# Attention with both heads of a query block as one step: thresholds on ScalarE, another order of ScalarE's work, weight rounding on GpSimd

### What does this kernel compute?

```python
# q, k, v: 4 x 8 heads x 576 x 64
scores = q @ k.T / 8
thresh = scores.max(-1) - tau
scores = where(scores >= thresh, scores, -1e9)
attn = exp(scores - scores.max(-1))
attn = attn / (attn.sum(-1) + 1e-9)
x = merge_heads(attn @ v)                       # 4 x 576 x 512
u = x + ((x.T @ U) @ V).T                       # mixing over tokens, rank 32
x = u + relu(u @ w_ch1) @ w_ch2                 # 512 -> 2048 -> 512
gate = sigmoid(causal_conv5(x, conv_w))         # per channel, 5 taps
out = (gate * (x @ w_val)) @ w_out
```

### What was edited?

One turn now handles units `2i` and `2i + 1`, both heads of one query block, on all engines. The two thresholds of a turn are one operation of ScalarE (Identity with scale -1 and the offset as bias) where they were one of VectorE. ScalarE's order within a turn changes: the spread of the inverse sums comes before the second exponential, the copy of the second half of the transposes after it. Rounding `w1` (the `hi` part) goes from ScalarE's copy to a multiplication by one on GpSimd, just before the `lo` part. The values' product of step m goes to banks of scores two units off, and waits for one unit of weights less. The end of the stage has one step less outside the loop.

```diff
-LAST_TURNS = STEPS - 3
+LAST_TURNS = STEPS - 2
...
     def col_of(n):
-        return (n + 1) % 6
+        return n % 6
...
     def value_bank(m):
-        return 2 * ((2 * m + 1) % 3) if m < LAST_TURNS else O_BANK
+        return 2 * (2 * m % 3) if m < LAST_TURNS - 1 else O_BANK
... weigh_values
         if m < LAST_TURNS:
-            pe.wait_ge(probs_done, 2 * m + 5)
+            pe.wait_ge(probs_done, 2 * m + 4)
... gpsimd
-        def w1_low(c):
-            until(pool, w1_hi_done, c + 1)
+        def split_w1(c):
             cols = slice(c * DM, (c + 1) * DM)
+            pool.wait_ge(w1_in, 16 * (c + 1))
+            nc.gpsimd.tensor_tensor(w1_hi[:, cols], stage[:], one[:].broadcast_to([P, DM]), ALU.mult
+                                    ).then_inc(w1_hi_done, 1)
+            pool.wait_ge(w1_hi_done, c + 1)
             nc.gpsimd.tensor_tensor(w1_lo[:, cols], stage[:], w1_hi[:, cols].bitcast(F32),
                                     ALU.subtract).then_inc(w1_lo_done, 1)
... tensor
             until(pe, probs_done, n - 2)
-            if a:
+            if not a:
                 until(pe, o_evac, n // 2 - 2)
...
-        for i in range(2, STEPS - 1):
-            turn_second(i - 2)
-            score_rows(2 * i + 1)
-            score_rows(2 * i + 2)
-            turn_first(i - 1)
-            weigh_values(pe, i - 2)
+        for i in range(LAST_TURNS):
+            if i > 0:
+                turn_second(i - 1)
+            score_rows(2 * i + 2)
+            score_rows(2 * i + 3)
+            turn_first(i)
+            if i > 0:
+                weigh_values(pe, i - 1)
... scalar
+        def threshold(first, last):
+            cols = slice(col_of(first), col_of(last) + 1)
+            act.wait_ge(max_done, last + 1)
+            nc.scalar.activation(thresh[:, cols], neg_max[:, cols], ACT.Identity, scale=-1.0,
+                                 bias=neg_offset[:]).then_inc(thr_done, 1)
...
         for i in range(STEPS - 1):
+            exponent(2 * i)
+            threshold(2 * i, 2 * i + 1)
             if i > 0:
-                guard_sums(i - 1)
-            if i > 1:
-                evac_second(i - 2)
+                spread_inverse(i - 1)
             exponent(2 * i + 1)
             if i > 0:
-                evac_first(i - 1)
-                spread_inverse(i - 1)
-            if i % QB == QB - 1:
-                w1_high(i // QB)
-            exponent(2 * i + 2)
+                evac_second(i - 1)
+            guard_sums(i)
+            if i < LAST_TURNS:
+                evac_first(i)
... vector
         for i in range(STEPS - 1):
-            maximum(2 * i + 1)
+            maximum(2 * i)
             if i > 0:
                 reciprocal_sums(i - 1)
-            maximum(2 * i + 2)
-            threshold(2 * i + 1, 2 * i + 2)
-            weights(2 * i + 1)
+            maximum(2 * i + 1)
             if i > 1:
                 normalise(dve, i - 2)
-            weights(2 * i + 2)
+            weights(2 * i)
+            weights(2 * i + 1)
```

More of the change, by code:

```diff
@@ L296, in work @@
                     until(pool, split_ready, hd - 2)
-                    w1_low(p - 2)
+                    split_w1(p - 2)
                     until(pool, w1_lo_done, p - 1)
@@ L326, in gpsimd @@
         pool.wait_ge(w1_lo_done, PAIRS - 2)
-        w1_low(PAIRS - 2)
+        split_w1(PAIRS - 2)
         pool.wait_ge(mix_in, 16 * 5)
@@ L342, in gpsimd @@
         pool.wait_ge(v_split, 1)
-        w1_low(PAIRS - 1)
+        split_w1(PAIRS - 1)
     def tensor(pe):
@@ L453, in tensor @@
         score_rows(0)
-        for i in range(2):
-            run_warm(4)
-            score_rows(2 * i + 1)
-            run_warm(4)
-            score_rows(2 * i + 2)
-        turn_first(0)
-        for i in range(2, STEPS - 1):
-            turn_second(i - 2)
-            score_rows(2 * i + 1)
-            score_rows(2 * i + 2)
-            turn_first(i - 1)
-            weigh_values(pe, i - 2)
+        run_warm(4)
+        score_rows(1)
+        run_warm(4)
+        for i in range(LAST_TURNS):
+            if i > 0:
+                turn_second(i - 1)
+            score_rows(2 * i + 2)
+            score_rows(2 * i + 3)
+            turn_first(i)
+            if i > 0:
+                weigh_values(pe, i - 1)
+        turn_second(LAST_TURNS - 1)
+        score_rows(2 * STEPS - 2)
         score_rows(2 * STEPS - 1)
@@ L469, in tensor @@
         transpose_tokens(1)
-        transpose_main(STEPS - 3, 1)
-        transpose_tails(pe, STEPS - 3)
         transpose_tokens(2)
@@ L527, in evac_main @@
                            psum[:, T_BANK].rearrange("p (a b) -> p a b", a=KM)[:, 0:KM - a, new]).then_inc(t_evac, 1)
-        def w1_high(c):
-            act.wait_ge(w1_in, 16 * (c + 1))
-            nc.scalar.copy(w1_hi[:, c * DM:(c + 1) * DM], stage[:]).then_inc(w1_hi_done, 1)
         def token_high(k):
@@ L565, in u_high @@
             nc.scalar.copy(high_part_of_u(d), u_cols(d)).then_inc(u_hi_done, 1)
-        exponent(0)
-        first_queries_high(2)
         for i in range(STEPS - 1):
+            exponent(2 * i)
+            if i == 0:
+                first_queries_high(2)
+            threshold(2 * i, 2 * i + 1)
             if i > 0:
-                guard_sums(i - 1)
-            if i > 1:
-                evac_second(i - 2)
+                spread_inverse(i - 1)
             exponent(2 * i + 1)
             if i > 0:
-                evac_first(i - 1)
-                spread_inverse(i - 1)
-            if i % QB == QB - 1:
-                w1_high(i // QB)
-            exponent(2 * i + 2)
-        guard_sums(STEPS - 2)
-        w1_high(PAIRS - 1)
+                evac_second(i - 1)
+            guard_sums(i)
+            if i == 0:
+                act.wait_ge(first_q_split[2], 1)
+            if i < LAST_TURNS:
+                evac_first(i)
+        exponent(2 * STEPS - 2)
+        threshold(2 * STEPS - 2, 2 * STEPS - 1)
         token_high(0)
@@ L586, in scalar @@
         token_high(1)
-        evac_main(STEPS - 3, 1)
-        evac_tails(act, STEPS - 3)
         guard_sums(STEPS - 1)
@@ L639, in maximum @@
                                     negate=True).then_inc(max_done, 1)
[L641 to L646, removed]
         def weights(n):
@@ L650, in weights @@
             dve.wait_ge(exp_done, n + 1)
-            dve.wait_ge(thr_done, STEPS + 1 if n == 2 * STEPS - 1 else (n + 1) // 2 + 1)
+            dve.wait_ge(thr_done, n // 2 + 1)
             until(dve, t_ready, 2 * m - 4)
@@ L686, in mix_sum @@
             nc.vector.tensor_tensor(u, psum[:, U_BANKS[d], 0:CHUNK], u, ALU.add).then_inc(u_sum, 1)
[L688 to L691, removed]
         for i in range(STEPS - 1):
-            maximum(2 * i + 1)
-            if i > 0:
-                reciprocal_sums(i - 1)
-            maximum(2 * i + 2)
-            threshold(2 * i + 1, 2 * i + 2)
-            weights(2 * i + 1)
+            maximum(2 * i)
+            if i == 0:
+                first_queries_low(1)
+            else:
+                reciprocal_sums(i - 1)
+            maximum(2 * i + 1)
             if i > 1:
                 normalise(dve, i - 2)
-            weights(2 * i + 2)
+            weights(2 * i)
+            weights(2 * i + 1)
+        maximum(2 * STEPS - 2)
+        reciprocal_sums(STEPS - 2)
         maximum(2 * STEPS - 1)
-        threshold(2 * STEPS - 1, 2 * STEPS - 1)
-        reciprocal_sums(STEPS - 2)
+        weights(2 * STEPS - 2)
         token_low(0)
```

### What did one profiled run look like?

The page is one execution under the profiler, slowest core; times in us unless marked ns, Lnnn a source line. Parts: engine busy times, 40 slices in busy tenths (PEclk is TensorE's granted clock), DMA queues, the critical chain, the costliest instruction groups (busy, mean ns, idle before and its releaser), DMA issues.

```text
span 875.0 us, 19273 instructions
## 1 busy us (share of the span) xinstructions
PE 789.3 (90%) x7866; PEld 743.4 (85%) x7866; DVE 488.6 (56%) x1075; ACT 367.0 (42%) x783; POOL 368.8 (42%) x294
## 2 busy tenths in 40 slices
PE   7777777777777788999999999999999999999998
PEld 6666666666666667999999999999999999999887
DVE  7999999999999997433223132231322323357331
ACT  5667677676667676332112121121221112243331
POOL 6755555555555420006419073280723709229000
PEclk8999999999999999999999999999999999999999
DMA  5422222222222200210000000000000102122312
GB/s 141 122 67 68 68 69 68 68 79 68 68 68 78 77 26 25 84 63 1 28 1 4 24 1 28 1 28 2 1 28 1 52 1 61 67 82 80 111 64 73
DMA packets 28775, 44.76 MB, mean 51 GB/s; under 512 B 5457, under 2 KB 15505, under 8 KB 28689
## 3 DMA queue, kind: packets, MB, share of 16 engines
q1 hardware_dynamic: 25648, 38.61, 15.4%
q10 hardware_dynamic: 3040, 4.93, 1.6%
HBM read 34.09 MB, written 8.85 MB: 49 GB/s over the span
## 4 chain that ended last, share of the span: by engine, by line
PE 65%; DVE 22%; issue 7%; ACT 6%; DVEq 0%; POOL 0%; ACTq 0%; POOLq 0%
DVE neg_max L638 10%; PE psum L898 8%; PE psum L899 8%; PE psum L897 8%; PE psum L884 8%; PE psum L882 8%; PE psum L883 8%; DVE probs L654 6%; DVE thresh L645 4%; PE psum L365 3%; ACT exp_scores L493 2%; ACT probs_t L515 2%; PE psum L1186 2%; PE psum L1188 2%; PE psum L1204 2%
## 5 line engine op out<-in xcount | busy, mean ns | idle before, releaser
L1030 DVE SCALAR_TENSOR_TENSOR h_lo<-psum,h_hi 128x288 fp32r<-128x288 f32 x128 | 58.6, 458 | 243.9 <-ACT h_hi L951 243.9
L951 ACT ACTIVATE h_hi<-psum 128x288 fp32r<-128x288 f32 x128 | 52.7, 412 | 255.4 <-PE psum L884 254.4
L493 ACT ACTIVATE exp_scores<-psum,neg_max 128x576 f32<-128x576 f32 x160 | 119.5, 747 | 73.8 <-DVE neg_max L638 73.8
L884 PE MATMUL psum<-u_split,w_lo 128*128 128x288 f32 x508 | 150.4, 296 | 0.0
L882 PE MATMUL psum<-u_split,w_hi 128*128 128x288 f32 x508 | 150.2, 296 | 0.0
L883 PE MATMUL psum<-u_split,w_hi 128*128 128x288 f32 x508 | 150.0, 295 | 0.0
L654 DVE SCALAR_TENSOR_TENSOR probs<-psum,thresh,exp_scores 128x576 f32<-128x576 f32 x160 | 130.3, 816 | 16.8 <-ACT exp_scores L493 7.7
L365 PE MATMUL psum<-qk_split 64*128 64x288 f32 x640 | 87.3, 319 | 48.8 <-DVE x_t L217 47.2
L638 DVE TENSOR_REDUCE neg_max<-psum 128x1 f32<-128x576 f32 x160 | 118.5, 747 | 4.7 <-PE psum L365 1.4
L1104 POOL TENSOR_TENSOR conv<-x_t,cw 128x576 f32<-128x576 f32 x14 | 16.1, 1153 | 242.2 <-DVE x_t L1038 241.6
L365 PEld LDWEIGHTS psum<-qk_split 64*128 64x128 f32 x640 | 63.8, 188 | 58.3 <-DVE probs L654 49.3
(11 more groups left out here) (138 smaller groups left out, 1761.8 us busy)
## 6 DMA issues: line engine op xcount, KB each, us to landing
qk_raw<-in_qk SPq DMA_DIRECT2D x60, 216.0 KB, 3.4
out<-o_sb ACTq DMA_DIRECT2D x17, 256.0 KB, 2.0
v_main<-in_v SPq DMA_DIRECT2D x16, 256.0 KB, 3.5
w_stage<-in_w SPq DMA_DIRECT2D x16, 256.0 KB, 2.6
conv<-in_w SPq DMA_DIRECT2D x16, 256.0 KB, 2.6
conv_dram<-conv SPq DMA_DIRECT2D x7, 576.0 KB, 2.8
gates<-conv_dram SPq DMA_DIRECT2D x7, 576.0 KB, 3.7
w_val_stage<-in_w_val SPq DMA_DIRECT2D x4, 256.0 KB, 3.1
```

The source lines that it names most:

```text
L493: nc.scalar.activation(halves(e_sb[:, n % 2]), scores(n), ACT.Exp, bias=neg_max[:, col_of(n):col_of(n) + 1]).then_inc(exp_done, 1)
L884: mm = nc.tensor.matmul(out, w1_lo[:, cols], u_hi[:, half, d], start=False, stop=(d == DB - 1))
```

### What were the times without the change?

| what | before |
|---|---|
| median time | 875.23 us |
| profiled execution: its time, its span | 876.79 us, 875.0 us |
| busy: PE, DVE, ACT, POOL | 90%, 56%, 42%, 42% |
| 100 to 200 us: PE, DVE, ACT, POOL busy | 74.89, 92.60, 70.14, 54.16 us |
| granted TensorE clock, 100 to 300 us | 1.00 |
| one exponential (ScalarE, 128x576) | 0.748 us |
| last `w1` part: rounded by ScalarE, `lo` by GpSimd | from 331.25 us, from 332.02 us |

### Did it help?

New time over old: 0.9518, so faster.

The kernel after takes 833.54 us, the median of four runs (833.09 to 834.24); the kernel before, run beside it, 875.88 us. The ratio is 0.9518, with a 95% interval of 0.9501 to 0.9534: 42.3 us less. The prediction said 843 us, 832 to 857 us.

A forecast was written before the change was run, and what follows sets the result against it. VectorE was taken to pace the attention loop at 4.07 us a step; without its threshold a new chain would bind at 3.65 us. 77 steps saving 0.42 us each give 32 us: 843 us, range 832 to 857 us.

The forecast's parts named there:

- VectorE set the pace: Attention loop before: two maxima of 0.747 us and two weights of 0.816 us per 4.07 us step, only about 0.3 us waiting.
- one slow and one fast threshold: VectorE's threshold before: 0.55 us while GpSimd wrote q_lo, ending together with it; 0.23 us with GpSimd quiet.
- the threshold's 0.51 us plus the gap around it: VectorE, per attention step: loses 0.51 us and a gap of some 0.1 us; 4.07 - 0.6 = 3.45 us if nothing else binds.
- The new chain at 3.65 us a step: Attention step after: first maximum, second maximum, threshold, spread inverse, second exponential, second weights, with 0.15 us of waits; 3.65 us.
- The threshold's own term: Threshold moved to ScalarE: about the cost of the small 128x2 operation there, 0.207 us.
- The closed loop of ScalarE and TensorE: Attention step: 3.5 us of ScalarE plus 0.6 us of transposes; without overlap 4.2 us, kernel 885 us; slower had chance 0.05.
- The rounding of the weights: Leaves ScalarE once in five steps (about 0.6 us) for GpSimd; some of that gain already in the 0.42 us.
- the 0.42 us that it had a step save: Attention loop: saving per step with 3.65 us taken as the new step; over 77 steps 32 us.

### Why was the prediction right, and where its sum was off?

**The outcome and its main cause.** The kernel went from 875.88 to 833.54 us, inside the range of 832 to 857 us and 9.5 us under the forecast of 843 us. What made it faster is that three things on the path of a step went away together: VectorE's threshold that waited for GpSimd, ScalarE's copy of transposes ahead of the second exponential, and the rounding of the weights on ScalarE. A step of the attention loop fell from 4.10 to 3.52 us. Undone one at a time in the new kernel the three cost 21.7, 26.5 and 5.6 us. The sum, 53.8 us, is more than the 42.3 us gained, since either of the first two obstacles by itself brings back much of the slow step. Done alone in the old kernel, the move of the thresholds brought 4.3 us (ratio 0.995, 0.9935 to 0.9965). No one part is the cause by itself.

**That VectorE set the pace, and its threshold waited for GpSimd: right.** The prediction read from one slow and one fast threshold that the slow one waits for GpSimd. Over the whole trace of before the threshold took 0.23 us in 34 steps and 0.76 us in the 46 with a GpSimd operation in flight, and in all of those its end lay within 0.15 us of that operation's end, in 32 of them within 0.03 us. With the threshold back on VectorE in the new order, a step took 3.32 to 4.28 us in the usual pattern of five and 3.37 us in the mean once GpSimd was idle. The Trainium skill, page "SBUF — State Buffer", section "Who interferes with whom", says why: a VectorE instruction with two inputs in SBUF, or in a two-port mode, which `tensor_scalar` can enter, shares a port with GpSimd, and whoever comes second is blocked until the other is through. This case agrees in both forms tried: `tensor_scalar` 0.23 and 0.76 us, and `scalar_tensor_tensor`, whose two inputs lie in SBUF, 0.16 and 0.76 us. The maxima, which read PSUM alone, show the other side: they stayed between 0.734 and 0.759 us, beside GpSimd operations and without.

**That the saving is the threshold's 0.51 us plus the gap around it: near in size, wrong as a reason.** The sum treated the threshold as the only obstacle of the old order: take 0.6 us from 4.07 us, and 3.45 us (3.47 us, exactly) is left until a new chain binds. With the thresholds on ScalarE and the rest as before, a plain step took 3.90 us. A second chain stood right behind the first, and in the new order with the copy put back between the exponentials it reads: maximum 0.68, exponential 0.74, threshold and its waits 0.19, copy 0.56, spread 0.20, exponential 0.65, weights 0.83 us, with 0.05 us of hand-over 3.90 us. It holds the moved threshold itself: in the old kernel the plain steps whose threshold met no GpSimd operation took only 3.65 and 3.71 us. The new order takes the 0.56 us copy out of this chain. The prediction had the new order's chain in its sum but never asked what the old order would do without the threshold, and so gave ScalarE's order no price. It is worth as much as the threshold: putting the copy of the first transposes back between the exponentials cost 26.5 us.

**The new chain at 3.65 us a step: mis-sized, and not the loop that binds.** The forecast took the chain from the first maximum over second maximum, threshold, spread and second exponential to the second weights. Its end is tight: in a full step of the kernel after, the second weights start 0.03 us after the second exponential ends. Its head is not: the threshold starts 0.20 us after the second maximum ends, because ScalarE gets to it only then, and VectorE has 0.33 us left to wait for the value product. From first maximum to first maximum it takes 3.58 us (196.41 to 199.99 us). The threshold's own term was 0.207 us and measured 0.295 us, because the small operation used as its price has no bias from a tensor. The Trainium skill, page "ScalarE: Activation LUTs", section "What ACT_TABLE_LOAD costs", gives each such operand about 93 ns; the trace agrees, 0.295 against 0.203 us. The 3.65 us was 0.13 us above the 3.52 us measured in the mean, 10 us over 77 steps, and that is the miss. That it is so small is partly luck, since the length belongs to another loop.

**The closed loop of ScalarE and TensorE, feared at 4.2 us a step and 885 us: it is there, at 3.57 us.** The prediction named it as the way to a slower kernel, if its operations don't overlap. They do overlap: an exponential of 0.75 us lets the next operation start after 0.64 us. The loop (first copy, exponential, threshold, spread, exponential, second copy, transposes, next first copy) then closes at 3.57 us, which is the full step that was measured. With the threshold back on VectorE and GpSimd idle, both the loop and the full step were 3.39 us, with the same matmuls. So the 0.18 us that the threshold takes up on ScalarE stands in every full step. TensorE, busy 96.4 of 100 us, has little left beyond that: 16.42 us of busy time in those five steps of 16.84 us. An order that takes the threshold out of this loop without putting it where it waits for GpSimd wasn't tried.

**The rounding of the weights: worth 5.6 us.** The prediction named it but left it inside the 0.42 us that it had a step save. With it back on ScalarE in the new order, one step of five takes 3.85 instead of 3.45 us. On GpSimd it is 1.04 us of work for each part, and the attention steps of the kernel after are no shorter once GpSimd is idle, so it costs nothing there. A threshold on VectorE can meet this work as well; so the 21.7 us are the price beside a GpSimd that is busier than in the old kernel.

**Left open.** How much the pairing of the two heads brings apart from ScalarE's order wasn't tried. The two kernels with the thresholds on ScalarE and the copy between the exponentials, one with the old pairing and one with the new, both run at 3.90 us a plain step; so with that copy in place the pairing brings nothing to it.

### What carries over to other kernels?

When a wait is read off as the limit, look for the chain that would be the limit without it before the saving is booked, and add to that chain what the repair puts on it: here moving the thresholds alone gave 4 of 42 us, and the same move was worth 21.7 us in the new order. Parts of a change have to be undone from the finished kernel as well as tried alone on the old one; the two prices can differ fivefold. A tiny VectorE operation with both inputs in SBUF costs what is left of the GpSimd operation beside it (up to 1.46 us here instead of 0.23 us). Moved to another engine it isn't free either: on ScalarE it lengthened the loop that then bound by 0.18 us. And an engine that the profile shows as nearly always busy, like TensorE here, need not be the one that sets the pace: compare with a run that has the same work in less time.

### What did the runs show of the hardware?

The other form of the threshold waits for GpSimd like the first; the reasons given for trying it had taken it to be free of the wait. Also, TensorE's granted clock can fall in a kernel that keeps it busier than another one in which it stays. In the new order with the threshold on VectorE, it fell in some stretches that the kernel after ran at 1.00:

```profile
160.00:170.00 10.00, 8.18 (x118) 6.74 (x120) 9.93 (x25) 6.65 (x16) 9.37 (x9) 1.00 0.18 46
170.00:180.00 10.00, 9.44 (x136) 8.10 (x132) 8.99 (x24) 8.16 (x17) 3.28 (x4) 0.83 0.36 102
```

The columns are the stretch, its length, the busy times of PE, PEld, DVE, ACT and POOL, the granted clock and the DMA's share and rate. 0.83 over ten us is a stretch partly at 1.2 GHz and mostly at 2.4 GHz. What a fall costs shows at 150 us of the same trace: the clock was 0.50 from 150 to 152 us, and 16 matmuls of a value product took 1.97 us there, 1.09 us elsewhere. Just before, TensorE had been idle for 0.88 us while VectorE's threshold waited for GpSimd. The usual round of five steps is 18.5 us, 3.70 us a step; the mean of 60 steps is 3.80 us, since some steps in such stretches took 4.2 to 4.85 us. By that, an estimate, about 6 of the 21.7 us come this way. But pauses alone don't decide it. The kernel before idles more (TensorE busy 74.9 of 100 us, single pauses of 1.74 us) and held 1.00 from 100 to 300 us. What decides it stays open.
